# Stacking 64 + 8 keys for the values' product: fewer matmuls, more transposes, other loads

## What was changed

Per head, 64 of the 72 keys are the "main" part: two heads x 64 keys fill one tile of 128 rows, so a pair of heads takes three matmuls. The remaining 8 keys of four heads are 32 rows; they are held three times (96 rows) with the high or low part of probabilities and values such that one matmul over the 96 rows gives all three products. A pair of heads takes 4 matmuls, a unit 16. For this GpSimd writes the scaled probabilities in another order, with four instructions instead of one, and TensorE transposes them in six instead of five. The splits into high and low of probabilities and values take more instructions each. The values are read into 11 pieces a batch instead of 10, spread over both units of a batch. Queries are loaded for a whole unit in 16 transfers (before: 36); for unit 0 in three transfers, transposed by TensorE (before: 36 transfers, transposed by VectorE).

```diff
-NPIECE = 2 * NC
+SMAIN = 64
+SREM = SP - SMAIN
+NR = 2
+NPT = KT + NR
+NPIECE = NC + NPT
...
-KV_STEPS = [2, 3, 5, 6, 7, 9, 10, 11, 13, 14]
+KV_AT = [(0, 2), (0, 3), (0, 6), (0, 7), (0, 9), (0, 10), (0, 14), (1, 2), (1, 3), (1, 6), (1, 7)]
+SC_STEPS = [0, 4, 8]
+Q_STEPS = [7, 8, 10, 11]
...
+    vb_rem = nxt("vb_rem", [NR, 2, 2, D], F32R)
+    vr_hi = nxt("vr_hi", [NR, D], F32R)
+    vr = nxt("vr", [NR, D], F32)
...
-            def load_q(b, r):
-
-                if not (isinstance(b, int) and 6 * b + r < NAT + 2):
-                    sp.wait_ge(qt_done, b * 6 + (r - 1))
-                for j in range(4):
-                    for i in range(NTR):
-                        first_t = (r % 6) * AT + i * TR
-                        src = q[bass.ds(b + r // 6, 1), j // 2::2, first_t:first_t + TR,
-                                (j % 2) * TR:(j % 2 + 1) * TR]
-                        sp.dma_start(q_raw[j * TR:(j + 1) * TR, r % 2, :, i, :],
-                                     src.rearrange("b m t d -> (b t) m d")).then_inc(q_in[r % 2], 16)
+            def load_q(bn, half, hh, dh):
+
+                one = slice(bn, bn + 1) if isinstance(bn, int) else bass.ds(bn, 1)
+                j = 2 * hh + dh
+                for m in range(KT):
+                    src = q[one, 2 * m + hh, half * UN:(half + 1) * UN, dh * TR:(dh + 1) * TR]
+                    sp.dma_start(q_raw[j * TR:(j + 1) * TR, m, :].rearrange("t (i d) -> t i d", d=TR),
+                                 src.rearrange("b (i t) d -> (b t) i d", t=TR)).then_inc(q_in, 16)
...
+                elif j < NC + KT:
+                    for e in range(2):
+                        src = v_heads[one, 2 * (j - NC) + e, 0:SMAIN, :].rearrange("b s n -> (b s) n")
+                        sp.dma_start(dst[e * SMAIN:(e + 1) * SMAIN, :], src).then_inc(landed, 16)
+                else:
+                    g = j - NC - KT
+                    src = v_heads[one, 4 * g:4 * g + 4, SMAIN:SP, :].rearrange("b h s n -> (b h) s n")
+                    for c in range(3):
+                        sp.dma_start(dst[c * TR:(c + 1) * TR, :], src).then_inc(landed, 16)
...
+                if j == NC:
+                    for r in range(NAT):
+                        sp.dma_start(q_raw0[0:AT, r, :].rearrange("t (h d) -> t h d", d=D),
+                                     q[0, :, r * AT:(r + 1) * AT, :].rearrange("h t d -> t h d")
+                                     ).then_inc(q0_in[r], 16)
+                load_piece(0, j, kv_raw0[:, j, :], kv0_in[j])
...
+            def q_transpose0(i):
+
+                pe.wait_ge(q0_in[i], 16)
+                if i == 0:
+                    pe.wait_ge(k2_done, 1)
+                a = att_set(-1, i)[0]
+                for c in range(KT):
+                    last = nc.tensor.transpose(a[:, c * AT:(c + 1) * AT], q_raw0[0:AT, i, c * P:(c + 1) * P],
+                                               ident[0:AT, 0:AT])
+                last.then_inc(qt_psum, 1)
...
             def prob_transpose(b, half, i):
-                r = 3 * (half + 1) + i
-                pe.wait_ge(prob_done, b * 6 + (r + 1))
-                _, bk_b, z = att_set(b, i)
-                for c in range(NC):
-                    last = nc.tensor.transpose(bk_b[:, c * AT:(c + 1) * AT],
-                                               probs[z][0:AT, c * P:(c + 1) * P], ident[0:AT, 0:AT])
+                pe.wait_ge(prob_done, b * 6 + (3 * (half + 1) + i + 1))
+                bk_a, bk_b, z = att_set(b, i)
+                for c in range(KT):
+                    nc.tensor.transpose(bk_b[:, c * AT:(c + 1) * AT],
+                                        prob_s[z][0:AT, c * P:(c + 1) * P], ident[0:AT, 0:AT])
+                for g in range(NR):
+                    cols = slice(H * SMAIN + g * AT, H * SMAIN + (g + 1) * AT)
+                    last = nc.tensor.transpose(bk_a[0:AT, g * AT:(g + 1) * AT], prob_s[z][0:AT, cols],
+                                               ident[0:AT, 0:AT])
                 last.then_inc(pt_psum, 1)
 
             def prob_v(b, half, m):
 
                 if m == 0:
                     pe.wait_ge(pt_lo_done, b * 6 + 3 * (half + 2))
-                    pe.wait_ge(vb_done, b * 4 + 4 * (half + 1))
+                    pe.wait_ge(vb_done, b * 2 + 2 * (half + 1))
                 if m >= 2 and not pro(b):
                     pe.wait_ge(xa_lo_done, b * 8 + (4 * (half + 1) + m - 1))
                 bank = pv_bank(b, m)
-                ops = [(vb, pt, m + j, j) for j in range(2)
-                       for vb, pt in ((vb_hi, pt_hi), (vb_lo, pt_hi), (vb_hi, pt_lo))]
-                for n, (vb, pt, c, j) in enumerate(ops):
-                    last = mm(bank[:, 0:UN], vb[:, j, m, :, :].rearrange("p a d -> p (a d)"),
-                              pt[:, c, :], start=(n == 0), stop=(n == len(ops) - 1))
-                last.then_inc(pv_psum, 1)
+                for n, (vb, pt) in enumerate(((vb_hi, pt_hi), (vb_lo, pt_hi), (vb_hi, pt_lo))):
+                    mm(bank[:, 0:UN], vb[:, m, :, :].rearrange("p a d -> p (a d)"), pt[:, m, :],
+                       start=(n == 0), stop=False)
+                mm(bank[:, 0:UN], vb_rem[0:AT, m // 2, m % 2, :, :].rearrange("p a d -> p (a d)"),
+                   pt_lo[0:AT, KT + m // 2, :], start=False, stop=True).then_inc(pv_psum, 1)
...
-                act.wait_ge(kv_summed, b * 10 + 20)
-                nc.scalar.mul(v_hi[:], v_sum[:], 1.0 / POOL).then_inc(v_hi_done, 1)
+                act.wait_ge(kv_summed, b * NPIECE + 2 * NPIECE)
+                for e in range(2):
+                    rows = slice(e * SMAIN, (e + 1) * SMAIN)
+                    nc.scalar.mul(vb_hi[rows, :, e, :], v_sum[rows, 0:KT, :], 1.0 / POOL)
+                nc.scalar.copy(vr_hi[0:AT], v_sum[0:AT, KT:NPT, :]).then_inc(v_hi_done, 1)
+
+            def q_out0(i):
+                act.wait_ge(qt_psum, i + 1)
+                nc.scalar.copy(q_ts[i][:].rearrange("p c t -> p (c t)"),
+                               att_set(-1, i)[0][:, 0:KT * AT]).then_inc(qt_done, 1)
...
+                raw = bk_b[:, 0:KT * AT].rearrange("p (c t) -> p c t", c=KT)
+                raw_r = bk_a[0:AT, 0:NR * AT].rearrange("p (c t) -> p c t", c=NR)
+                nc.scalar.copy(pt_hi[:, 0:KT, cols], raw)
+                nc.scalar.copy(pt_hi[0:AT, KT:NPT, cols], raw_r).then_inc(pt_hi_done, 1)
...
             def values_lo(b):
                 dve.wait_ge(v_hi_done, b + 2)
-                nc.vector.scalar_tensor_tensor(out=v_lo[:], in0=v_sum[:], scalar=1.0 / POOL,
-                                               in1=v_hi[:].bitcast(F32), op0=ALU.mult,
-                                               op1=ALU.subtract).then_inc(v_lo_done, 1)
+                for e in range(2):
+                    rows = slice(e * SMAIN, (e + 1) * SMAIN)
+                    nc.vector.scalar_tensor_tensor(out=vb_lo[rows, :, e, :], in0=v_sum[rows, 0:KT, :],
+                                                   scalar=1.0 / POOL, in1=vb_hi[rows, :, e, :].bitcast(F32),
+                                                   op0=ALU.mult, op1=ALU.subtract)
+                nc.vector.scalar_tensor_tensor(out=vr[0:AT], in0=vr_hi[0:AT].bitcast(F32), scalar=v_neg[0:AT],
+                                               in1=v_sum[0:AT, KT:NPT, :], op0=ALU.mult, op1=ALU.add
+                                               ).then_inc(v_lo_done, 1)
...
+                nc.vector.tensor_tensor(pt_lo[:, 0:KT, cols], raw, pt_hi[:, 0:KT, cols].bitcast(F32),
+                                        ALU.subtract)
+                nc.vector.scalar_tensor_tensor(out=pt_lo[0:AT, KT:NPT, cols],
+                                               in0=pt_hi[0:AT, KT:NPT, cols].bitcast(F32),
+                                               scalar=p_neg[0:AT], in1=raw_r, op0=ALU.mult, op1=ALU.add
+                                               ).then_inc(pt_lo_done, 1)
...
+                        if not (known and 2 * b + half == NU - 2):
+                            if f == 14:
+                                q_transpose(b + half, 1 - half, 0)
                         if not (known and b == PAIRS - 1):
-                            if half == 0 and f in KV_STEPS:
-                                pool_piece(b, KV_STEPS.index(f))
-                            if half == 1 and f == 2:
+                            if (half, f) in KV_AT:
+                                pool_piece(b, KV_AT.index((half, f)))
+                            if half == 1 and f == 9:
...
+            def values_expand(b, g):
 
                 pool.wait_ge(v_lo_done, b + 2)
-                j = n % 2
-                src, dst = ((v_hi, vb_hi), (v_lo, vb_lo))[n // 2]
-                vs = src[:, j:j + KT, :].bitcast(F32).rearrange("p c (o d) -> p c o d", o=1)
-                mv = v_mask[:, :, j, :].rearrange("p m (a o) -> p m a o", o=1)
-                nc.gpsimd.tensor_tensor(dst[:, j, :, :, :], vs.to_broadcast([P, KT, 2, D]),
```

(186 more changed lines are left out.)

49 lines of the change are left out of this document (20 added, 29 removed).

## The computation

```python
k_p = k.reshape(B, H, 72, 8, D).mean(axis=3)
v_p = v.reshape(B, H, 72, 8, D).mean(axis=3)
scores = q @ k_p^T / sqrt(D);  scores -= max(scores)
attn = exp(scores);  attn /= sum(attn) + 1e-9
x = (attn @ v_p), heads side by side        # 4608 tokens x 512
x = elu(x @ w_in) @ w_out                   # network A, 512 -> 2048 -> 512
out = g(x @ w2_in) @ w2_out                 # network B, g = P(h) / (Q(h) + 1e-6)
```

## Baseline

| | |
|---|---|
| time, median of 3 runs | 1805.82 us (1805.05 to 1806.4) |
| profiled execution: its time, its span | 1806.21 us, 1804.5 us |
| TensorE busy, of the span | 1774.1 us, 98% |
| VectorE, ScalarE, GpSimd busy | 66%, 51%, 30% |
| from 200 to 800 us: TensorE busy | 599.37 of 600 us, granted clock 1.00 |
| from 0 to 40 us: granted clock in stretches of 10 us | 1.00, 0.70, 0.79, 0.66 |
| from 62 to 100 us: TensorE and VectorE busy | 33.81 and 33.75 of 38 us |
| DMA, share of the 16 engines, from 10 to 20 us | over 1, saturated |
| DMA, share from 200 to 800 us | 0.17 |

### Its profile

How to read it: one execution, slowest core, us unless ns; L and a number is a source line. 1 busy time by engine, 2 the same in 40 slices (tenths; PEclk the granted TensorE clock), 3 DMA queues, 4 the chain that set the end, 5 groups by cost and what they waited for, 6 DMA issues and landing times. The chain is left out here.

```text
span 1804.5 us, 30773 instructions
## 1 busy us (share of the span) xinstructions
PE 1774.1 (98%) x10738; PEld 1609.5 (89%) x10738; DVE 1186.0 (66%) x1999; ACT 926.0 (51%) x1730; POOL 547.3 (30%) x536
## 2 busy tenths in 40 slices
PE   6999999999999999999999999999999999999998
PEld 6999999999999999999999787888887888788887
DVE  6864655646546555465445887777777777777775
ACT  2533333333333333333336778676767676767675
POOL 2323332333333323333223232222222222222222
PEclk8999999999999999999999999999999999999999
DMA  9310211202111121021015101010101010101000
GB/s 231 82 37 21 65 28 46 52 11 77 26 40 46 28 62 38 22 66 27 19 44 167 50 1 47 1 47 1 47 1 48 1 47 1 48 1 47 1 24 24
DMA packets 134537, 75.45 MB, mean 42 GB/s; under 512 B 87280, under 2 KB 111856, under 8 KB 134384
## 3 DMA queue, kind: packets, MB, share of 16 engines
q1 hardware_dynamic: 130928, 73.06, 14.5%
q10 hardware_dynamic: 3456, 0.39, 0.2%
HBM read 54.53 MB, written 18.87 MB: 41 GB/s over the span
## 5 line engine op out<-in xcount | busy, mean ns | idle before, releaser
L1050 POOL TENSOR_TENSOR ga_lo<-g_a,ga_hi 128x288 fp32r<-128x288 f32 x256 | 209.1, 817 | 632.0 <-ACT ga_hi L619 632.0
L1056 POOL TENSOR_TENSOR gb_lo<-g_b,gb_hi 128x512 fp32r<-128x512 f32 x144 | 189.2, 1314 | 540.0 <-ACT gb_hi L662 540.0
L453 PE MATMUL hid<-xa_hi,w_hi 128*128 128x288 f32 x1024 | 307.4, 300 | 5.6 <-DVE w_lo L790 4.4
L453 PE MATMUL hid<-xa_hi,w_lo 128*128 128x288 f32 x1024 | 302.4, 295 | 0.0
L453 PE MATMUL hid<-xa_lo,w_hi 128*128 128x288 f32 x1024 | 301.9, 295 | 0.0
L466 PE MATMUL acc<-ga_hi,w_hi 128*128 128x288 f32 x1024 | 284.8, 300 | 0.0
L467 PE MATMUL acc<-ga_hi,w_lo 128*128 128x288 f32 x1024 | 279.8, 295 | 0.0
L613 ACT ACTIVATE e_a<-e_a 128x288 f32<-128x288 f32 x256 | 113.5, 443 | 303.4 <-DVE e_a L876 302.8
L876 DVE TENSOR_SCALAR e_a<-hid 128x288 f32<-128x288 f32 x256 | 116.3, 454 | 185.8 <-PE hid L453 184.0
L503 PE MATMUL acc<-w_hi,gb_hi 128*128 128x512 f32 x576 | 229.4, 398 | 3.3 <-ACT x_sb L627 2.5
L488 PE MATMUL hid<-xb_hi,w_hi 128*128 128x512 f32 x576 | 227.3, 395 | 2.2 <-issue 2.2
(11 more groups left out here) (91 smaller groups left out, 3373.5 us busy)
## 6 DMA issues: line engine op xcount, KB each, us to landing
x_t<-x_sb SPq DMA_DIRECT2D x64, 144.0 KB, 1.8
xb_lo<-x_t SPq DMA_DIRECT2D x9, 1024.0 KB, 5.6
out<-out_sb SPq DMA_DIRECT2D x36, 256.0 KB, 2.0
q_raw<-in_q SPq DMA_DIRECT2D x552, 16.0 KB, 1.7
kv_raw<-in_k SPq DMA_DIRECT2D x32, 256.0 KB, 2.6
kv_raw<-in_v SPq DMA_DIRECT2D x32, 256.0 KB, 2.6
w_raw<-in_moe_w_in SPq DMA_DIRECT2D x32, 256.0 KB, 3.6
w_raw<-in_moe_w_out SPq DMA_DIRECT2D x32, 256.0 KB, 4.3
```

The source lines that it names most:

```text
L453: last = mm(hid[f % 2][:, 0:UN], w[:, f, c * P:(c + 1) * P], x[half][:, c, :], start=(n == 0), stop=(n == 3 * KT - 1))
L1050: nc.gpsimd.tensor_tensor(ga_lo[:, f % 2, :], g_a[:, f % 2, :], ga_hi[:, f % 2, :].bitcast(F32), ALU.subtract).then_inc(ga_lo_done, 1)
L1056: nc.gpsimd.tensor_tensor(gb_lo[f // 2 % 2][:, f % 2, :], g_b[:, f % 2, :], gb_hi[f // 2 % 2][:, f % 2, :].bitcast(F32), ALU.subtract).the ...
```

## A guess before measuring

TensorE was taken to set the pace, waiting only 4.9 us from 62 to 900 us. Gains of 11.7 + 1 + 4 + 2 = 18.7 us, of which 17 were kept, gave 1789 us, range 1781 to 1797.

## On the chip

New time over old: 0.9896, so faster.

The changed kernel takes 1786.92 us (median of 4 runs, 1785.72 to 1788.15) against 1805.57 us before (4 runs, 1805.05 to 1806.4): 18.65 us less, a ratio of 0.9896 with a 95% interval of 0.9879 to 0.9913. The forecast was 1789 us.

What follows compares the result with a forecast made beforehand.

Steps and rivals of the forecast that it cites:

- The matmuls removed come off one for one, 1.06 us a unit: TensorE, units inside network A: 8 fewer matmuls a unit shorten the kernel nearly one for one, 1.06 us each unit.
- Three more transposes a unit cost 0.28 us: TensorE, each unit: 3 added transposes at 0.094 us each cost 0.28 us, leaving 0.78 us less a unit.
- 11.7 us over 15 units: Steady part: 0.78 us less a unit, over the 15 units inside network A, gains 11.7 us.
- The start gains 4 us, and 1 us by the product: Start: queries land some 6 us sooner, less added costs, estimated 4 us gained; unit 0's product loses 8 matmuls, 1 us.
- The first unit gains 2 us, VectorE being nearly full: First unit: TensorE waited 3.9 us for split weights; three summed pieces of 0.94 us move out, about 2 us gained.
- GpSimd's four instructions fit into its step, no new wait: GpSimd's scaling: 1.15 us in one instruction becomes an estimated 1.8 us in four, within about 3.2 us; no wait expected.
- The way to a slower kernel through GpSimd: Slow reordered writes: 45 transposed tiles in network A each wait 0.8 us, 36 us, about 1825 us; slower overall 0.05.

## Looking back

### Why the prediction was right, and where it was not

The main cause of the 18.65 us is the number of matmuls in TensorE's full instruction stream. With two matmuls a pair of heads put back into the changed kernel, which makes 128 of them, it took 1803.97 us, 17.05 us more than the 1786.92 us of the change (uncertain by about 1 us); with only those 128 left out of the kernel before, it took 1789.88 us, 16.8 us less than 1806.69 us beside it. 128 x 0.133 us, the distance between two matmuls in the trace, is 17.0 us. All other parts of the change together are worth 2 to 3 us, and 2.7 to 3.4 us of gain lie in network B, where an accident of code placement gives them: without it the other parts are worth about nothing.

- **"The matmuls removed come off one for one, 1.06 us a unit": right.** The two steps with the values' product went from 4.77 to 4.24 us each. The reason given, that TensorE waited only 4.9 us in 838 us, is what made it so.
- **"Three more transposes a unit cost 0.28 us": right, measured 0.24** (each of the three steps with transposes takes 3.71 instead of 3.63 us). The fourth matmul of a pair, over 96 rows, costs 0.13 us like any other.
- **"11.7 us over 15 units": the mechanism right, the term too small.** Units 1 to 14 alone gave 14.6 us by TensorE's weight loads (825.13 to 810.57). By count they give 14 x (1.06 - 0.24) = 11.5 us. The rest, 3 us, had two sources that the sum left out. First, the transposes of the next keys and ScalarE's 0.8 us of copies out of them moved one step ahead, so that they no longer stand before the eviction of a finished unit, for which TensorE waited 0.25 us. Putting them back brought the step from 3.19 to 3.44 us and 1.5 us over six such places. Second, the scores no longer wait for queries, since these are read a unit ahead; steps longer by 0.6 and 0.9 us in units 2 and 12 are gone. That no wait for queries is left is seen; that reading them ahead did it was not tried by itself.
- **"The start gains 4 us, and 1 us by the product": wrong in sign.** The step that failed is that the queries' late landing (17.6 us) set the start, and that what came behind it would only move up. The queries were indeed transposed by 16 us. But the values' pieces, 14 transfers behind them, let their sums end at 22.2 us, only 1.1 us sooner; and from there to the first product it took 17.3 us instead of 14.1. In the trace 1.4 us of the 3.2 lie between the sums and the softmax (the values' splits, three instructions on ScalarE and then three on VectorE, where there had been one of each, all before the softmax in VectorE's order), 1.1 in GpSimd's scaling of the three tiles (7.1 instead of 6.0 us), 1.1 behind it (the transposes, held up by TensorE's idle-time work, with the granted clock at half until 37.9 us before and 37.5 us after, and the copies in two instructions each), less 0.4 in the softmax. So the product began 2.1 us later, though it then gave its own 1 us. With six of the 14 transfers issued from another queue the sums ended 1.2 us sooner and the time was 1786.1 us: the transfers were a part of it, the chain the larger one. The split of the 3.2 us is read from the traces and not tested piece by piece.
- **"The first unit gains 2 us, VectorE being nearly full": the direction right, about 1.3 us.** By TensorE's weight loads, from the first product to the end of unit 0 it took 3.4 us less (74.62 to 71.19). Of these, 1.26 are the starting product and 1.06 that of the unit, less 0.24 for its transposes; some 1.3 remain. With only the 128 matmuls left out of the kernel before, the same stretch took 72.17 us, so the rest of the change does give about this much. That the three summed pieces that moved out of the first unit are the cause was not tried: TensorE's waits for split weights fell only from 4.4 to 3.5 us, and a new wait of 0.5 us for the probabilities' low part came.
- **"GpSimd's four instructions fit into its step, no new wait": right.** They take 1.04 + 0.80 = 1.84 us in the first tile against an estimated 1.8, and for the tiles of all units one takes 1.04 us and each of the other three 0.29 us (medians); TensorE did not wait for them once between 62 and 900 us. The way to a slower kernel through GpSimd did not open.
- **Not foreseen: 2.8 us in network B, whose instructions are the same.** Its TensorE loop stopped twice at its return, for 1.45 and 1.64 us, in the kernel before, and not in the changed one. The change had moved the loop by 68 matmuls: it has 68 fewer ahead of it. Moving it by 60 with idle work in the start of the kernel before removed the stops (1803.35 instead of 1806.73 us, of which network B is 2.7 us and an earlier first product 1.1 us, less 0.7 us lost between); moving it by 68 in the changed kernel brought them back (network B 800.8 instead of 798.6 us). This is a gain that the change got by luck.

So the sum came out right, 18.7 us before the forecast cut it to 17, and 18.65 measured, but that closely only by luck, because errors cancelled: the start was overestimated by 6 us, units 1 to 14 were underestimated by 3.6 us and network B by 2.8 us. The main term, the matmuls, was not luck.

### What to carry to other kernels

Where one engine's stream has no gaps, count its instructions and multiply by their distance in the trace; a contraction that leaves remainders can be packed by stacking them, high and low parts included, as 96 rows cost what 128 do. Look in the order of the helper engines for work that stands in front of an eviction: 0.8 us of copies moved one step gave back 0.25 us each time. And before crediting a change with 0.2%, compare the stretches it does not touch: code that moved may have changed them, and a few instructions of padding in an idle stretch can be tried for it.

### What was not expected of the hardware

- A loop's place in TensorE's code matters. In three traces (the kernel before, that kernel with 128 matmuls left out, and the changed kernel with 68 idle-time transposes more) the engine stopped at both returns of network B's loop, six matmuls into the new pass, for 1.45 to 2.01 us, with 15 or 16 instruction packets of 16 KB fetched in 300 us. In the other five traces there was neither. By the traces' records the loop of 768 matmuls begins after 8086 or 7958 matmuls in the three, and after 8018 or 8146 in the five: the places 128 matmuls apart behave alike. The Trainium skill, page "Runtime: NRT & Kernel Launch", section "Instruction fetch mechanics", says that TensorE's instruction memory of 128 KiB is refilled in blocks of 16 KiB, 256 instructions, that the cost of a block's boundary is mostly hidden, and that a taken branch to a target outside the window then held stalls the engine until it is fetched.
- Network B's tiles took 89.49 us in most executions and 89.07 us in one (the one with the keys' transposes put back), with matmuls 0.232 instead of 0.233 us apart and the granted clock at 1.00 in nearly all of it; in the run with the changed kernel's loop moved by 68 matmuls the last two tiles went over from the one to the other. That is 3.3 us of 1787 and stays unexplained.
- The granted clock fell to half for 3.4 us near 77 us and near 1002 us in the trace of the kernel before. Early in network B it fell so in six of the eight traces; in that of the changed kernel it did so at neither place. In the 5 us ahead of the two falls TensorE had been busy for 3.2 and 2.5 us. Where TensorE was not the limit this cost little. In the first place, the step in it took 5.16 us instead of the 3.77 us of a trace without the fall (the kernel before with 128 matmuls left out), but the three steps behind it took 1.2 us less. In the second, from the last eviction of network A to the first of network B it took 92.8 us with the fall and without it.
